# Attention's products with V: 100 moving columns in place of 65

**Profile.** One profiled execution on the slowest core, in us unless ns is written; L12 is line 12 of the kernel. 1 busy time (PEld: TensorE's weight loads), 2 busy tenths in 40 slices (PEclk: granted clock), 3 DMA queues, 4 the chain that ended last, 5 costly groups with the idle time before them and its releaser, 6 DMA issues.

```text
span 499.6 us, 8283 instructions
## 1 busy us (share of the span) xinstructions
PE 482.9 (97%) x3138; PEld 416.8 (83%) x3138; DVE 299.1 (60%) x654; ACT 265.8 (53%) x477; POOL 214.7 (43%) x195
## 2 busy tenths in 40 slices
PE   8899999999999999989979999999999999999997
PEld 7666666787898998879969888998889988899885
DVE  3587767278635434841386677777656766676450
ACT  2687787156616426443555645666437563355432
POOL 2799979921050025883345573543233531350000
PEclk9999999999999999999989999999999999999999
DMA  9999995000100000100221221212215122120103
GB/s 199 186 199 206 228 237 188 1 1 0 45 0 1 0 2 0 54 31 1 64 105 43 85 84 54 75 44 83 85 48 203 45 85 84 48 80 1 42 1 126
DMA packets 52091, 38.28 MB, mean 77 GB/s; under 512 B 34140, under 2 KB 44380, under 8 KB 51548
## 3 DMA queue, kind: packets, MB, share of 16 engines
q1 hardware_dynamic: 52052, 37.76, 28.5%
HBM read 34.60 MB, written 3.15 MB: 76 GB/s over the span
## 4 chain that ended last, share of the span: by engine, by line
PE 72%; DVE 8%; POOL 6%; SPq 4%; DMA 3%; ACT 3%; issue 2%; DVEq 0%; POOLq 0%; ACTq 0%
PE bank L1386 9%; PE bank L1385 9%; PE bank L1384 9%; PE bank L1368 8%; PE bank L1369 8%; PE bank L1367 8%; PE bank L1336 3%; PE bank L1338 3%; PE bank L1337 3%; DMA vblocks<-in_v 3%; PE bank L1154 2%; PE bank L1156 2%; PE bank L1155 2%; DVE hx L987 2%; DVE ln L1002 2%
## 5 line engine op out<-in xcount | busy, mean ns | idle before, releaser
L620 POOL TENSOR_TENSOR wraw<-wraw 128x256 f32<-128x256 f32 x64 | 81.7, 1277 | 121.5 <-DMA wraw<-in_w_in 117.7
L1367 PE MATMUL bank<-yhi,whi 128*128 128x384 f32 x224 | 75.3, 336 | 2.6 <-ACT u L793 2.1
L1386 PE MATMUL bank<-vhi,g_lo 128*128 128x512 f32 x192 | 76.3, 398 | 0.0
L1385 PE MATMUL bank<-vlo,g_hi 128*128 128x512 f32 x192 | 76.0, 396 | 0.0
L1368 PE MATMUL bank<-ylo,whi 128*128 128x384 f32 x224 | 75.7, 338 | 0.0
L1369 PE MATMUL bank<-yhi,wlo 128*128 128x384 f32 x224 | 75.2, 336 | 0.0
L1384 PE MATMUL bank<-vhi,g_hi 128*128 128x512 f32 x192 | 75.1, 391 | 0.0
L1336 PE MATMUL bank<-lnt_hi,wout_hi 128*128 128x384 f32 x128 | 45.7, 357 | 3.1 <-DVE lnt_lo L1041 3.1
L1367 PEld LDWEIGHTS bank<-yhi,whi 128*128 128x128 f32 x224 | 42.2, 188 | 7.2 <-ACT u L793 2.8
L1368 PEld LDWEIGHTS bank<-ylo,whi 128*128 128x128 f32 x224 | 42.2, 188 | 4.1
L1338 PE MATMUL bank<-lnt_lo,wout_hi 128*128 128x384 f32 x128 | 43.1, 337 | 0.0
(11 more groups left out here) (127 smaller groups left out, 1021.3 us busy)
## 6 DMA issues: line engine op xcount, KB each, us to landing
wraw<-in_w_in SPq DMA_DIRECT2D x32, 256.0 KB, 2.8
vraw<-in_w_out SPq DMA_DIRECT2D x16, 512.0 KB, 3.4
vblocks<-in_v SPq DMA_DIRECT2D x15, 256.0 KB, 5.2
kraw<-in_k SPq DMA_DIRECT2D x16, 192.0 KB, 6.8
qraw<-in_q SPq DMA_DIRECT2D x16, 192.0 KB, 4.2
out<-osb SPq DMA_DIRECT2D x12, 256.0 KB, 2.1
vw<-in_v SPq DMA_DIRECT2D x7, 384.0 KB, 7.6
win_raw<-in_w_in SPq DMA_DIRECT2D x4, 512.0 KB, 5.4
```

What stands on the lines that cost most here:

```text
L620: pool.tensor_tensor(w[:, :, dst, :], w[:, :, x, :], w[:, :, y, :], ALU.subtract).then_inc(w2in_sums, 1)
L1367: pe.matmul(dst, whi[s][:, i, wb - 1, :], yhi[b][:, yb, i, :], start=(first and i == 0), stop=False, skip_group_check=True)
L1385: pe.matmul(dst, g_hi[:, n % GSLOTS, cols], vlo[s][:, odd, :], start=False, stop=False)
L1386: last = pe.matmul(dst, g_lo[:, n % GSLOTS, cols], vhi[s][:, odd, :], start=False, stop=final)
```

**Old kernel.**

| | before |
|---|---|
| time, median of 3 | 497.7 us (496.62 to 499.44) |
| the profiled execution's own time | 501.37 us |
| its span in the profile | 499.6 us |
| TensorE busy | 482.9 us, 97% of the span |
| TensorE weight loads busy | 416.8 us, 83% |
| VectorE / ScalarE / GpSimd busy | 299.1 / 265.8 / 214.7 us |
| granted TensorE clock, mean | 0.996 of full speed |
| first and last start of a product with V | 16.1 us and 99.0 us |

**Computes.**

```python
k_sum = k.reshape(B, H, nb, block, D).max(axis=3)      # block 32
v_sum = v.reshape(B, H, nb, block, D).mean(axis=3)
scores_l = np.where(np.abs(pos[:, None] - pos[None, :]) < 16, scale * (q @ k^T), -1e9)
scores_s = scale * einsum('bhsd,bhnd->bhsn', q, k_sum) + np.log(block)
a = softmax(concatenate([scores_l, scores_s]))
attn_out = a @ concatenate([v, v_sum])                 # (2, 8, 768, 64)

x = attn_out.transpose(0, 2, 1, 3).reshape(1536, 512)
h = x @ w_in                                           # 512 -> 1024
solu = h * softmax(h)
x = (solu - mean) / sqrt(var + 1e-6) * g_ln @ w_out    # 1024 -> 512
g = elu(x @ w2_in)                                     # 512 -> 2048
out = g @ w2_out                                       # 2048 -> 512
```

**Change tried.** Each product with V streams 100 columns of `vw` in place of 65: its own 65 and the first 35 of the window that lies behind. It writes 100 columns of the bank. The 35 extra results fall in the columns of the product that comes next there, which overwrites them, or behind the last ones, and nothing reads them. Two kinds of product stay at 65: that of the last window of the second head, and, for the first four pairs, that of window 3, whose follower is filled in later.

```diff
         T_LAG, PV_LAG, X_LAG = 2, 3, 6
+        WIDE = D1 + 35
...
                 for h in range(2):
                     c0 = (u % TG * 2 + h) * D1
                     for i in range(2):
-                        q0 = h * P + i * SUB
-                        last = pe.matmul(psO[i * SUB:(i + 1) * SUB, c0:c0 + D1], pt[0:KEYS, u % 2, q0:q0 + SUB],
-                                         vw[0:KEYS, v, h, 2 * t + i, :], start=True, stop=True)
+                        q0, j = h * P + i * SUB, 2 * t + i
+
+                        alone = (h == 1 and j == SUBS - 1) or (n < PARTED and j == FIRST - 1)
+                        width = D1 if alone else WIDE
+                        last = pe.matmul(psO[i * SUB:(i + 1) * SUB, c0:c0 + width], pt[0:KEYS, u % 2, q0:q0 + SUB],
+                                         vw[0:KEYS, v, :, :, :].rearrange("p h j c -> p (h j c)")[
+                                             :, (h * SUBS + j) * D1:(h * SUBS + j) * D1 + width],
+                                         start=True, stop=True)
                 last.then_inc(attn_done, 1)
```

**Forecast.** TensorE was taken to bound attention: 5.6 us of longer products, less 0.2 for those kept at 65 columns and 1.3 to 2.1 of waits, left some 3.5 to 4; +3.8 us gave 501.5 us, 8 in 10 between 499.4 and 503.4.

**Outcome.** Change in run time: +0.49%.

| | before | 100 columns | ratio |
|---|---|---|---|
| median | 497.24 us (495.9 to 500.33) | 499.89 us (498.26 to 501.59) | 1.0049, 95% interval 1.0033 to 1.0065 |
| the profiled execution's own time | 501.37 us | 501.59 us | |
| its span | 499.6 us | 499.8 us | |

The change costs 2.65 us, 0.5%, with an interval of 0.33% to 0.65%. Both medians are of 16 executions. The two profiled executions lie within 0.2 us of each other, because the profiled one of before is about 4 us above its median; so the difference isn't to be read from the two spans, and steps inside attention are compared instead.

What follows compares the result with a forecast made beforehand.

Steps and rivals of the forecast that it cites:

- TensorE bounds attention: Attention, 28 to 42 us: the chain that ended last is TensorE alone; busy 19.44 of the 20 us from 28 to 48.
- Price per unit, 0.117 us, and 5.4 us in all: Products with V: a unit grows from 0.38 to about 0.50 us; 5.6 us over 48 units, less 0.2 us.
- 0.2 us were taken off for the 16 products that stay at 65 columns: Products with V in attention: a few stay at 65 columns, which takes 0.2 us off the 5.6 us.
- A fixed 0.16 us behind the products stays: Behind a unit's four products: 0.16 of their 0.38 us is the drain before the next instruction.
- Nothing to gain from the clock: Attention: nothing gains, since the granted clock is already 1.00 there.
- Take off 1.3 to 2.1 us for waits for GpSimd and VectorE: Attention: TensorE waited 1.3 us for GpSimd and 0.8 us for VectorE; a later TensorE finds these done.
- The other side: Loads and GpSimd pace 47 to 85 us; only the last six units count, 0.7 us; ends at 498.5 us, no change.
- slower by over 0.5%: Whole kernel: outcome of a slowdown above 0.5%, chance 0.75.
- within 0.5%: Whole kernel: outcome of a change of at most 0.5%, chance 0.21.

**Why the prediction was right, and which term was off.**

The main cause of the 2.65 us: TensorE sets the pace of attention, and each unit's four products with V hold it 0.11 us longer when they stream 100 columns, 0.49 in place of 0.38 us. That would be 5.4 us over 48 units. About half was absorbed by waits that TensorE had anyway, the greater part by short ones for copies on ScalarE and VectorE that come back with every pair of heads.

The prediction was +3.8 us, 501.5 us: 5.4 us of longer products, less 1.3 to 2.1 us of waits.

- **TensorE bounds attention.** Right. After the change the chain that ended last is TensorE from 22 us to the end of attention, with one gap of 0.45 us, and the engine is busy 20.00 of 20 us from 66 to 86 us.
- **Price per unit, 0.117 us, and 5.4 us in all.** Right. The steps from one unit's products to the next that hold no wait grew by 0.10 to 0.11 us. With part of the loads and of GpSimd's sums left out, going from 100 to 130 columns added 4.6 us to attention, which scales to 5.4 us for 35. A small part of the sum was off: 0.2 us were taken off for the 16 products that stay at 65 columns. They save almost nothing: a step that holds two of them is 1.22 us long, the same step without them 1.23, since each runs beside one of 100 columns.
- **A fixed 0.16 us behind the products stays.** Right. A unit's products hold the chain 0.38, 0.49 and 0.59 us at 65, 100 and 130 columns; less four times two passes at 2.4 GHz (0.22, 0.33, 0.43 us) that leaves 0.16 us each time. The Trainium skill says on its page TensorEngine Tiling (Array Packing), section Key Properties, that a change of tiling mode drains TensorE. The trace agrees: the first transpose of probabilities takes 0.26 us on the chain behind the scores, which use 64x64 tiles, and 0.11 us behind the transposes of K or Q, which like it use the whole array.
- **Nothing to gain from the clock.** Right for attention: granted 1.00 in both.
- **Take off 1.3 to 2.1 us for waits for GpSimd and VectorE.** This is the term that was off. The measured change is 2.65 us, so 2.75 of 5.4 were absorbed. The 2.1 us were two rows of the list of TensorE's waits; five more rows held 2.0 us, and the engine's idle time from 20 to 101 us was 5.2 us before and 1.2 after. Most of what recurs is hardly in that list: in the kernel before TensorE was held about 0.06 us ahead of Q's transposes, 0.09 ahead of K's and 0.12 ahead of every second group of transposed rows, 0.27 us per pair of heads, most of it shown as "issue". With half of the loads and sums for the block means left out, and with them nearly all long waits, 65 to 100 columns still cost 2.95 us and not 5.4. Of these waits one is shown by a run: with ScalarE's second copy of K left out as well, the step of 1.76 us at 65 columns became 1.64, the one at 100 columns stayed, and the price of 35 columns for six units grew from 0.38 to 0.51 us. That the two others are for VectorE's low halves of the rows was only read from the trace and from the order that the kernel sets: in the kernel before these end at 41.71 us and the weight load of K's transposes starts at 41.83.
- **The other side: loads and GpSimd set the pace from 47 to 85 us and take up all that is lost ahead of it, 498.5 us.** Wrong for the whole change, partly true for small ones. With 100 columns in only a third of the units, either third, the kernel took 498.35 and 498.25 us beside 497.57, about half of what their longer steps add up to, and in the profile of the first the chain went through GpSimd from 29 to 44 us. With the later half of the block means left out (2 MB of loads and GpSimd's sums over them), at 65 columns 1.8 us went with the waits for them, and at 100 columns 499.53 us remained beside 498.35 for the kernel before. The change uses up this slack, some tenths of a microsecond to one, and costs full price beyond it. How much of it falls on a given execution stays open, since these waits differ between profiles.

The measured 499.89 us is at the lower edge of the range, 499.4 to 503.4. Of the 1.6 us below 501.5 the term of the waits makes 1.15; the other 0.46 is the starting point, 497.7 us from three executions, which is 497.24 by sixteen. Of the three outcomes the one held most likely, slower by over 0.5% (0.75), didn't come about: the measured ratio of 1.0049 lies just inside "within 0.5%" (0.21), though its interval reaches to both sides of that line. So the forecast held in its mechanism and its price, with little to spare.

**What to carry to other kernels.**

- Price longer work on the bounding engine by its streaming, and then look for what it can hide behind by comparing the steps of a repeating cycle: where equal work takes 1.76 us once and 1.64 the other time, there is a wait of 0.12 us, whether the list of waits has it or not.
- Slack bends the price. With the loads lightened the first 35 columns cost 3.2 us and the next 30 cost 4.6; a second, larger dose tells slack from a low price, which one dose can't. In the whole kernel, where the long waits vary, the bend was 2.4 and 3.2 us and harder to see.
- A busy share near one isn't proof that no slack is left: TensorE was busy 19.44 of 20 us by the profile, with 0.27 us of short waits in each 9.3. Read the idle time itself and add it up over the whole stage: 5.2 us here, where 2.1 us were reckoned with. The Trainium skill says on its page Trainium Kernel Development and Optimization, section Performance Expectations, that matmul busy time is a bad metric for the distance to the limit, since matmuls are pipelined. The trace agrees in part: in a cycle of 9.32 us the profile counts 9.11 as busy, so it shows 0.21 of the 0.27 us as idle.

**What the runs showed of the hardware.**

Outside of the change, one stretch costs more than the effect of several of these edits. In the first profile of the changed kernel the clock falls to half, 1.2 GHz, for 3.4 us behind 256 us, after TensorE had waited 2.1 us for ScalarE at the start of the last layer (stretches of 12 and 4 us; after the busy times of the engines: granted clock, DMA share, GB/s):

```profile
250.00:262.00 12.00, 9.44 (x40) 7.90 (x39) 9.72 (x11) 7.48 (x10) 5.73 (x4) 0.86 0.32 116
255.00:259.00 4.00, 2.75 (x9) 2.56 (x10) 3.64 (x4) 2.14 (x3) 2.89 (x2) 0.70 0.01 3
```

The first profile of the kernel before has the same fall, its second has none. Of 29 executions of the kernel before, 23 had a mean granted clock of 0.998 or more and took 497.26 us on average; the 6 below took 499.00. For the changed kernel, run beside them, these were 5 with 499.64 and 7 with 500.71 us. By the executions with the higher clock alone the change costs 2.4 us in place of the 2.87 that the medians give. In two later groups the kernel before was below 0.998 in 10 and in 8 of 23 executions, so whether the change makes the fall more frequent isn't shown.

The four 64-wide products of a unit run in pairs beside each other: eight records of two passes of 65 columns (54 ns each) fit with the fixed 0.16 us into 0.38 us, where one after the other they would take 0.43 us without it. That a record is two passes is taken over from the fp32 transposes, where a record of 128 columns holds the chain for 0.11 us and one pass at 2.4 GHz would be 0.05. The narrow products show the pairing by themselves: with 130 columns elsewhere, the step in which two of the four products stay at 65 takes 1.32 us and the same step without them 1.33; one after the other they would save about 0.1.
